# Attention ahead of two MLPs: weights divided and transposed one step later

**Profiler page.** How to read it: one execution, slowest core, us unless ns; L and a number is a source line. 1 busy time by engine, 2 the same in 40 slices (tenths; PEclk the granted TensorE clock), 3 DMA queues, 4 the chain that set the end, 5 groups by cost and what they waited for, 6 DMA issues and landing times.

```text
span 1571.1 us, 29186 instructions
## 1 busy us (share of the span) xinstructions
PE 1537.3 (98%) x10808; PEld 1357.8 (86%) x10808; DVE 761.3 (48%) x1418; ACT 647.3 (41%) x1362; POOL 614.4 (39%) x629
## 2 busy tenths in 40 slices
PE   6979999999999999999999999999999999999999
PEld 3548889898989889898999989898988898989898
DVE  4774545445454544446444534444534544544343
ACT  4665444444454544444433323333323333323232
POOL 1336434434343434434454434433433433432222
PEclk9989999999999999999999999999999999999999
DMA  9982212212121212112336456547456546544642
GB/s 378 401 311 68 97 54 77 73 56 90 37 96 30 84 53 82 67 63 102 129 136 261 156 231 221 210 163 286 166 202 246 204 169 261 193 195 177 232 182 106
DMA packets 63082, 249.24 MB, mean 159 GB/s; under 512 B 5392, under 2 KB 22800, under 8 KB 46864
## 3 DMA queue, kind: packets, MB, share of 16 engines
q1 hardware_dynamic: 62992, 248.01, 41.9%
HBM read 200.28 MB, written 47.71 MB: 158 GB/s over the span
## 4 chain that ended last, share of the span: by engine, by line
PE 92%; DVE 4%; ACT 2%; issue 1%; DMA 1%; POOL 0%; SPq 0%; DVEq 0%; ACTq 0%
PE ps L1548 25%; PE ps L1526 22%; PE ps L1163 19%; PE ps L1176 18%; PE ps L220 3%; PE ps L129 1%; DVE max L686 1%; PE ps L834 1%; PE ps L845 1%; PE ps L801 0%; DVE sum L724 0%; DVE a L716 0%; PE ps L154 0%; DVE max L713 0%; PE ps L775 0%
## 5 line engine op out<-in xcount | busy, mean ns | idle before, releaser
L1548 PE MATMUL ps<-w_down,h_part 128*128 128x512 f32 x1728 | 428.7, 393 | 0.0
L1365 POOL TENSOR_TENSOR h_part<-c,h_part 128x384 fp32r<-128x384 f32 x192 | 210.2, 1099 | 470.1 <-ACT h_part L1394 470.1
L1526 PE MATMUL ps<-x,w_up 128*128 128x384 f32 x2016 | 383.2, 336 | 0.3 <-issue 0.2
L1548 PEld LDWEIGHTS ps<-w_down,h_part 128*128 128x128 f32 x1728 | 321.5, 188 | 58.3
L1526 PEld LDWEIGHTS ps<-x,w_up 128*128 128x128 f32 x2016 | 357.4, 188 | 16.6 <-issue 1.0
L1163 PEld LDWEIGHTS ps<-h_part,w_rest 128*128 128x128 f32 x2304 | 313.3, 188 | 54.8 <-issue 50.0
L1163 PE MATMUL ps<-h_part,w_rest 128*128 128x288 f32 x2304 | 346.4, 299 | 1.5 <-DVE y_out L1119 1.4
L1176 PE MATMUL ps<-a_part,m_part 128*128 128x288 f32 x2304 | 337.9, 295 | 5.7 <-DVE hid L1127 3.7
L1176 PEld LDWEIGHTS ps<-a_part,m_part 128*128 128x128 f32 x2304 | 315.4, 188 | 10.2 <-DVE hid L1127 5.0
L1046 POOL TENSOR_TENSOR h_part<-hid,h_part 128x288 fp32r<-128x288 f32 x192 | 160.5, 836 | 359.9 <-ACT h_part L1084 359.9
L1127 DVE TENSOR_TENSOR hid<-hid,ps 128x288 f32<-128x288 f32 x192 | 86.4, 450 | 283.0 <-ACT hid L1082 283.0
(11 more groups left out here) (93 smaller groups left out, 955.9 us busy)
## 6 DMA issues: line engine op xcount, KB each, us to landing
w_up<-w2d SPq DMA_DIRECT2D x48, 1792.0 KB, 7.2
w_down<-w2d SPq DMA_DIRECT2D x48, 1024.0 KB, 7.4
w2d<-ring SPq DMA_DIRECT2D x56, 256.0 KB, 2.0
k<-kT SPq DMA_DIRECT2D x8, 1152.0 KB, 11.5
q<-qT SPq DMA_DIRECT2D x8, 1152.0 KB, 11.7
yT<-y_out SPq DMA_DIRECT2D x16, 576.0 KB, 3.0
x_raw<-yT SPq DMA_DIRECT2D x6, 1536.0 KB, 10.4
v<-v SPq DMA_DIRECT2D x8, 1024.0 KB, 12.2
```

Of the source, the lines that this page charges most:

```text
L1365: nc.gpsimd.tensor_tensor(part[:, 1, :], c[:, k, :], part[:, 0, :].bitcast(F32), ALU.subtract).then_inc(h_lo, 1)
L1526: last = nc.tensor.matmul(bank(pair, j), W.tile(pair, j, w, k), xin.x[turn][:, j, x, k, :], start=(k == 0 and q == 0), stop=(k == 1 and q ...
L1548: last = nc.tensor.matmul(ps[:, t, :], h_part[:, pair % 2, k, h, at:at + P], W.down[:, pair % 2, f, w * BANK:w * BANK + BANK], start=(pair ...
```

**Old kernel.**

| quantity | value |
|---|---|
| time, median of 3 runs | 1571.76 us (1571.1 to 1573.29) |
| profiled execution, its own time | 1572.93 us |
| its span in the trace | 1571.1 us |
| TensorE (PE) busy | 1537.3 us, 98% |
| VectorE (DVE) busy | 761.3 us, 48% |
| ScalarE (ACT) busy | 647.3 us, 41% |
| GpSimd (POOL) busy | 614.4 us, 39% |
| DMA, mean over the span | 159 GB/s |
| first MLP product starts at | 112.24 us |

**Reference program.**

```python
def sm_attn(qq, kk, vv):
    s = scale * np.matmul(qq, kk.transpose(0, 1, 3, 2))
    s = s - np.max(s, axis=-1, keepdims=True)
    a = np.exp(s)
    a = a / (np.sum(a, axis=-1, keepdims=True) + 1e-09)
    return np.matmul(a, vv)
p_packed = sm_attn(p, k, v)
out = sm_attn(q, p_packed, p_packed)
...
rms = np.sqrt(np.mean(x * x, axis=-1, keepdims=True) + 1e-06)
xn = x / rms * rms_g
g = xn @ w_gate
silu = g * (1.0 / (1.0 + np.exp(-g)))
x = silu * (xn @ w_val) @ w_out
h = x @ w_in
return (h * (1.0 / (1.0 + np.exp(-1.702 * h)))) @ w_out2
```

**Patch.** The back of batch b is spread over up to three steps. Exponentials go to one of two buffers by batch; the sums, one common epsilon addition and one reciprocal for all chunks, the division, the transposes and the copies run in steps b to b+2, with three buffers of the transposed weights. The copies of scores use other PSUM banks for each half, and the order of the work changes on every engine. In the last step, both first chunks of the folded weights are formed, and the scale of the first half is refined and applied on GpSimd. The first half's raw weights come by a GpSimd copy, not from memory. The loads of w_gv are issued behind the last q. Sums and division of the last batch move into the first MLP half.

```diff
-    T2_BANKS = (0, 2, 2)
-    T1_BANKS = (7, 3, 4)
+    T2_BANKS = (2, 0, 3)
+    T1_BANKS = (7, 5, 6)
...
-    X0_AT = {B - 5: (0, 1), B - 4: (2, 3)}
-    SUM0_AT, SCALE0_AT = B - 3, B - 2
-
-    M0_AT = {B - 2: 0, B - 1: 1}
+    X0_AT = {B - 6: (0, 1), B - 5: (2, 3)}
+    SUM0_AT = B - 4
...
-        step(4, (0,))
-        step(5, (1, 2))
-        step(6, (3, 4))
-        step(7, (5,))
+        step(4)
+        step(5, (0, 1))
+        step(6, (2, 3))
+        step(7, (4, 5))
...
+    def back_sum(dve, b, j):
+        cs, n = unit2(j)
+        if b == 0 and j == 0:
+            dve.wait_ge(sum2_set, 1)
+        dve.wait_ge(exp2_done, NU * b + j + 1)
+        at = slice(cs[0], cs[-1] + 1)
+        e = a2[b % 2][0:n, at, :].rearrange("p c (h k) -> p (c h) k", k=NP)
+        nc.vector.tensor_reduce(sum2[0:n, at, :].rearrange("p c h -> p (c h)"), e, AX.X,
+                                ALU.add).then_inc(sum2_done, 1)
+
+    def back_inverse(dve, i, sums, at):
+
+        if i > 0:
+
+            dve.wait_ge(a2_done[1], min(i, B - 1))
+        dve.wait_ge(sum2_done, sums)
+        nc.vector.tensor_scalar(sum2e[:, at, :], sum2[:, at, :], ATT_EPS, None, ALU.add).then_inc(sum2e_done, 1)
+        dve.wait_ge(sum2e_done, i + 1)
+        nc.vector.reciprocal(inv2[:, at, :], sum2e[:, at, :]).then_inc(inv2_done, 1)
...
         front_pkg(0)
         for b in range(B):
-            if b == B - 1:
-                scale.split_lo(pool, 0, 0)
-            for j in range(NU):
-                quotient(b, j)
             if b + 1 < B:
                 front_pkg(b + 1)
+            else:
+                scale.refine(pool, nc.gpsimd, 0)
+                scale.scale(pool, nc.gpsimd, 0, 0)
+                scale.split_lo(pool, 0, 0)
+            if b >= 1:
+                quotient(pool, b - 1, NU - 1, b)
+            if b == 1:
+
+                pool.wait_ge(aT_done[0], 1)
+                pool.wait_ge(aT_done[1], 1)
+                nc.gpsimd.tensor_copy(s.a_raw[:, 0, :, :], aT[0][:, :, 0:HALF]).then_inc(s.a_in[0], 16)
+            if b + 1 < B:
+                quotient(pool, b, 0, b)
+                quotient(pool, b, 1, b)
...
         def step(b):
+            if b == B - 1:
+                scale.inverse(dve, 0)
+            back_sub(b, 0)
             if b + 1 < B:
                 front_inverse(b + 1)
+            if b >= 1:
+                back_sum(dve, b - 1, NU - 1)
             if b == B - 1:
-                scale.refine(dve, nc.vector, 0)
-                scale.scale(dve, nc.vector, 0, 0)
-            back_sub(b, 0)
+                back_inverse(dve, b, NU * b, slice(NC - 1, NC))
             back_sub(b, 1)
             if b == B - 1:
-                chunk_lo(M0_AT[b])
-            back_sum(b, 0)
+
+                back_sub(b, 2)
+                chunk_lo(0)
+                chunk_lo(1)
+                return
+            if b == SUM0_AT:
+                scale.mean(dve, 0, ps[SS0_BANK])
+            front_pk(b + 1)
+            back_sum(dve, b, 0)
+            back_sum(dve, b, 1)
+            back_inverse(dve, b, NU * b + 2, slice(0, NC))
             if b + 2 < B:
                 front_max(b + 2)
...
             back_sub(b, 2)
-            back_sum(b, 1)
-            back_sum(b, 2)
-            if b == B - 2:
-                chunk_lo(M0_AT[b])
...
+            if b == B - 1:
+                pe.wait_ge(s.pkg_in, 16)
+                folded.up(pe, 0, 0, M0_BANKS[0])
+
+                pe.wait_ge(sub2_done, NU * b + 2)
+                folded.up(pe, 0, 1, M0_BANKS[1])
+                pe.wait_ge(aT_done[NU - 1], b - 1)
+                t2(b - 1, NU - 1)
...
-    FRESH = Slots(start=2, chunk={0: 2, 1: 3, 4: 4, 6: 5}, x=(2, 3), total=5, inverse=6, refine=7, scale=8, split=9)
+    FRESH = Slots(start=2, chunk={0: 2, 2: 3, 5: 4, 7: 5}, x=(3, 4), total=6, inverse=8, refine=9, scale=9, split=10)
...
+    SUMS_AT = {3: 0, 4: 1}
+    QUOTIENT_AT = {5: 0, 6: 1, 7: 2}
     LATE_AT = {8: (0, 1), 9: (2,)}
```

More of the change, by code:

```diff
@@ L31 @@
 Left = namedtuple("Left", "down copy_act copy_dve store all_read y_read products_read")
-Late = namedtuple("Late", "transpose copy store scores_read copied")
+Late = namedtuple("Late", "sums quotient transpose copy store scores_read copied")
 class Map:
@@ L419, in attention @@
-    k1, = s.map.row(s.map.SECOND, ("k1", [P, G, S], F32))
+        ("pkg", [P, 2, G, NP], F32), ("a2_odd", [P, NC, NE * P], F32))
+    k1, a1 = s.map.row(s.map.SECOND, ("k1", [P, G, S], F32), ("a1", [P, NE, S], F32))
     v1, = s.map.row(s.map.SECOND + 16 * KB, ("v1", [P, NC, G * P], F32))
-    q1, = s.map.row(s.map.SECOND + 32 * KB, ("q1", [P, G, S], F32))
+    q1, a2_even = s.map.row(s.map.SECOND + 32 * KB, ("q1", [P, G, S], F32), ("a2_even", [P, NC, NE * P], F32))
     q_sb, k_sb, v_sb = (q0, q1), (k0, k1), (v0, v1)
-    (a2, ident, max1, bias1, sum1, sum1e, inv1, max2, sum2, sum2e, inv2, aT0) = s.map.row(
-        s.map.RAW, ("a2", [P, NC, NE * P], F32), ("ident", [P, P], F32), ("max1", [P, NE], F32),
+    (aT0, ident, max1, bias1, sum1, sum1e, inv1, max2, sum2, sum2e, inv2) = s.map.row(
+        s.map.RAW, ("aT0", [P, NE, S], F32), ("ident", [P, P], F32), ("max1", [P, NE], F32),
@@ L426, in attention @@
         ("bias1", [P, NE], F32), ("sum1", [P, NE], F32), ("sum1e", [P, NE], F32), ("inv1", [P, NE], F32),
         ("max2", [P, NC, H], F32), ("sum2", [P, NC, H], F32), ("sum2e", [P, NC, H], F32),
-        ("inv2", [P, NC, H], F32), ("aT0", [P, NE, S], F32))
-    aT1, = s.map.row(s.map.Y, ("aT1", [P, NE, S], F32))
-    aT = (aT0, aT1)
+        ("inv2", [P, NC, H], F32))
+    aT1, aT2 = s.map.row(s.map.Y - 256, ("aT1", [P, NE, S], F32), ("aT2", [P, NE, S], F32))
+    aT, a2 = (aT0, aT1, aT2), (a2_even, a2_odd)
@@ L448, in attention @@
+    M0_BANKS = ([ps[5], ps[6]], [ps[7], ps[1]])
+    X0_AT = {B - 6: (0, 1), B - 5: (2, 3)}
+    SUM0_AT = B - 4
     q_in, k_in, v_in, v_in_rest, p_in = two("q_in"), two("k_in"), two("v_in"), two("v_in_rest"), two("p_in")
@@ L455, in attention @@
     max2_done, sub2_done, exp2_done = sem("max2_done"), sem("sub2_done"), sem("exp2_done")
-    sum2_done, sum2e_done, inv2_done = sem("sum2_done"), sem("sum2e_done"), sem("inv2_done")
+    sum2_set, sum2_done, sum2e_done, inv2_done = sem("sum2_set"), sem("sum2_done"), sem("sum2e_done"), sem("inv2_done")
     a2_done = [sem(f"a2_done{j}") for j in range(NU)]
-    t2_done, aT_done = sem("t2_done"), sem("aT_done")
+    t2_done = [sem(f"t2_done{j}") for j in range(NU)]
+    aT_done = [sem(f"aT_done{j}") for j in range(NU)]
     def chunk(c):
@@ L492, in store_aT @@
         def store_aT(b):
-            sp.wait_ge(aT_done, NU * b + NU)
-            sp.dma_start(aTd[b, :, :, :], aT[b % 2][:, :, :]).then_inc(s.a_stored[b % 2], 16)
+            for j in range(NU):
+                sp.wait_ge(aT_done[j], b + 1)
+            sp.dma_start(aTd[b, :, :, :], aT[b % 3][:, :, :]).then_inc(s.a_stored[b % 3], 16)
         def step(b, chunks=()):
@@ L499, in step @@
                 load_q(b + 2)
-            if b >= 1:
-                store_aT(b - 1)
+            if b >= 2:
+                store_aT(b - 2)
+            if b + 3 < B:
+                sp.wait_ge(p1_done, b + 2)
+                load_v(b + 3)
             if b + 4 < B:
@@ L504, in step @@
                 load_kp(b + 4)
-            if b + 3 < B:
-                sp.wait_ge(p1_done, b + 2)
-                load_v(b + 3)
             for c in chunks:
@@ L527, in sync @@
         step(0)
+        sp.wait_ge(s.pk_stored[0], 16)
+        sp.dma_start(s.pk_c[:, :, :], pkd[0, :, :, :]).then_inc(s.pk_in, 16)
+        sp.wait_ge(s.pkg_stored[0], 16)
+        sp.dma_start(s.pk_g[:, :, :], pkgd[0, :, :, :]).then_inc(s.pkg_in, 16)
         step(1)
[L530 to L534, removed]
@@ new lines, in sync @@
+        step(4)
+        step(5, (0, 1))
+        step(6, (2, 3))
+        step(7, (4, 5))
+    def store_last(sp):
+        for b in (B - 2, B - 1):
+            for j in range(NU):
+                sp.wait_ge(aT_done[j], b + 1)
+            sp.dma_start(aTd[b, :, :, :], aT[b % 3][:, :, :]).then_inc(s.a_stored[b % 3], 16)
+    def back_sum(dve, b, j):
[7 more added lines that the diff above has]
+                                ALU.add).then_inc(sum2_done, 1)
@@ new lines, in back_inverse, with quotient @@
+    def back_inverse(dve, i, sums, at):
[5 more added lines that the diff above has]
+        nc.vector.reciprocal(inv2[:, at, :], sum2e[:, at, :]).then_inc(inv2_done, 1)
+    def quotient(pool, b, j, i):
+        cs, n = unit2(j)
+        pool.wait_ge(inv2_done, i + 1)
+        e = a2[b % 2][0:n, cs[0]:cs[-1] + 1, :].rearrange("p c (h k) -> p (c h) k", k=NP)
+        r = inv2[0:n, cs[0]:cs[-1] + 1, :].rearrange("p c h -> p (c h)")
+        nc.gpsimd.tensor_tensor(e, e, r.unsqueeze(2).broadcast_to([n, len(cs) * H, NP]),
+                                ALU.mult).then_inc(a2_done[j], 1)
@@ L548, in gpsimd, with last_sums, last_quotient @@
+    def last_sums(dve, part):
+        if part == 0:
```

(150 more changed lines are left out.)

29 lines of the change are left out of this document (10 added, 19 removed).

**Predicted.** VectorE was taken to bound the attention steps, TensorE the kernel from the first MLP half on. Plain steps minus 2 us, extra-product steps minus 1.5, last two minus 5.5, first half plus 1: minus 8, about 1563.5 us, range 1556.5 to 1571.

**After the run.** The edit hardly moved the run time (+0.23%).

The changed kernel took 1576.14 us (median of 20 executions, 1574.28 to 1580.09), the kernel before 1573.09 us (20 executions, 1571.10 to 1574.29). The ratio is 1.0023, 95% interval 1.0017 to 1.0030: slower by about 3 us, where 8 us less had been forecast. The profiled execution took 1576.52 us; its span is 1574.7 us.

What follows compares the result with a forecast made beforehand.

Steps and rivals of the forecast that it cites:

- the last two steps: Last two attention steps: from 26.5 us to 21 us, between their TensorE work (18.62 us) and now, minus 5.5 us.
- the first half: First MLP half, busy 57.02 of 60.80 us: gets late sums and divisions and a tighter scale chain, plus 1 us.
- three plain steps, 0 to 2: Plain attention steps: from 9.80 us to about 9.1 us, minus 0.7 us for each of three, minus 2 us together.
- three steps with extra products, 3 to 5: The three attention steps with extra products: minus 1.5 us together.
- VectorE holds the steps, and spreading the work frees it: Attention steps: the kernel waits for VectorE, busy 8.79 of 9.80 us in a plain step; division, transpose, copy move one step later.
- Plain steps come down by 0.7 us each, to 9.1, with 8.5 us of TensorE work as the floor: Plain attention steps: 9.80 us falls to about 9.1; TensorE's work stays, so 8.5 us is the floor.
- The DMA share is at 1.01, so shorter steps could come to wait for loads: Attention steps: with DMA share already 1.01, shorter steps could wait for loads, so the whole gap was not taken.
- The strongest way to the other side is a stall of the first half and the GpSimd scale chain, at 1576 us: First MLP half: late sums, divisions and GpSimd scale chain cost more than steps gain, near 1576 us; slower by over 0.2%: 0.14.

**Why the prediction was wrong.**

**Main cause.** The change was forecast to save 8 us by taking latency out of the eight attention steps, and cost 3. The saving was lost mostly because TensorE's own instructions came late. They arrive in 16 KB packets, which the profile counts on the same 16 DMA engines as the loads of q, k and v, and these are fully occupied there (share 1.02). In the changed kernel TensorE stood still for 4.33 and 2.17 us in the middle of groups of matmuls, and went on 1.39 and 1.34 us after such a packet had ended. With half of q, k and v left out from batch 2 on it took 1569.51 us, 6.6 us less, and the pauses shrank to 1.31 and 0.59 us; the kernel before gained nothing from the same cut (1572.73 us, ratio 1.0005). So with fewer loads the change is 3.0 us faster than the kernel before (ratio 0.9981), and with all of them 3.0 us slower (1.0023). That the pauses belong to the instruction stream and not to the data is shown by useless transposes put at its start: the pauses moved to other places of the program, all on one grid of about 125.5 matmuls.

The Trainium skill, page "Runtime: NRT & Kernel Launch", section "Instruction fetch mechanics", says that instructions come in blocks of 16 KiB, 256 instructions, and calls the cost of a block boundary mostly hidden. The grid agrees with the first: 125.5 matmuls with their weight loads are 251 instructions, and waits add a few. The second holds for most boundaries here, since of the 11 packets up to the first MLP product of the changed kernel two came with a pause, but not for these two, of 4.33 and 2.17 us.

**The second cause.** Between 8 us less and 3 us more lie 11 us. By the run with half of the loads, late instructions and the lower clock behind them are 6.6 of these. The other 4.4 are in the last two steps and the first MLP half, which were to give 4.5 us and gave 0.15: from step 6 to the 16th pair of gate and value products (a half has twelve) it took 86.21 us before and 86.06 behind the change.

**What the pauses cost beyond themselves.** Steps 0 to 3 took 41.98 us with half the loads and 47.83 with all: 5.85 us, of which 4.60 are the pauses. Behind the first pause TensorE's clock was lower: 16 score matmuls there took 1.22 us, and with half the loads 0.72; the granted clock of the stretch was 0.92 and 1.00, that is 1.2 GHz for a part of it and 2.4 GHz throughout. No run takes the remaining 1.25 us apart. The prediction had no term for the clock.

**Point by point.** The terms of the sum beside what the traces show, in us against the kernel before. The forecast's last two steps end at 112.24 us, which is where the second pair of gate and value products of the MLP starts (the first starts at 105.64 us); so they are measured to the second pair, and the first half from there to the 16th pair. A step is counted from its first score matmul.

| term | forecast | changed | changed, half of the loads |
|---|---|---|---|
| start to step 0 | 0 | -1.64 | -2.17 |
| three plain steps, 0 to 2 | -2 | +4.70 | +0.43 |
| three steps with extra products, 3 to 5 | -1.5 | +0.55 | -2.08 |
| the last two steps | -5.5 | +0.70 | +1.27 |
| the first half | +1 | -0.85 | -0.80 |

With half of the loads the start and steps 0 to 5 together give 3.82 us, where 3.5 had been forecast; 2.17 of it are the start, which had no term.

- *VectorE holds the steps, and spreading the work frees it:* right in the main. VectorE's work in steps 0 to 3 fell from 33.90 to 30.81 us. One epsilon addition of 185 ns replaced three, and the wait of 2.3 us for the scaled product in step 6 is now 0.4 us.
- *Plain steps come down by 0.7 us each, to 9.1, with 8.5 us of TensorE work as the floor:* this step failed. A floor from busy time takes it that the engine always has an instruction to run. Step 0 did come down, from 10.48 to 8.53 us. Step 1 had been 9.79 us and took 14.83: TensorE reached the place of the first pause in its stream 2.5 us earlier than in the kernel before, and the block behind it came 2.3 us later. Two groups of square products, 1.3 us, also moved from step 4 to the steps before it.
- *The DMA share is at 1.01, so shorter steps could come to wait for loads:* the crowding was seen, but as a wait for operands, for which some of the gain was held back. No matmul waited for k, v or q there. What waited was the stream itself.
- *The last two steps come down by 5.5 us:* this step failed too, and not by the late instructions, since with half of the loads they are 1.27 us longer than in the kernel before. Step 6 went from 12.78 to 9.54 us, in part because the forming of a chunk of the folded weights, 1.0 us, left it. But from the start of step 7 to the first product it took 13.59 us, not 8.11. Before, VectorE's sums of the last batch stood between the first and the second pair; now both first chunks and the scale chain stand ahead of the first pair: TensorE waits 3.11 us there, behind the split of the scaled weights and the last division of batch 6, both on GpSimd.
- *The first half pays 1 us:* the waits were mis-sized. From the second pair on the half is 0.85 us shorter, since the sums no longer stand there, but from the fourth pair to the 16th it is 3.10 us longer. TensorE waits 1.30 us for a chunk that comes one pair later and 1.60 us for the split that does. With the places of chunks, squares and scale among the pairs put back as before, these waits went and the twelve pairs took 48.04 us, not 50.76, but the kernel took 1575.67 us, hardly less, since a chunk then lengthened the first pairs by 1.7 us.
- New waits: TensorE waits 5.0 us in steps 0 to 6 for the exponential of the next scores, whose maxima now stand behind this step's sums on VectorE. Putting the maxima first cut this to 1.9 us and cost more elsewhere: 1578.23 us, with 11.9 us of waits for GpSimd's divisions.
- *The strongest way to the other side is a stall of the first half and the GpSimd scale chain, at 1576 us:* both parts are there, but with half of the loads the same kernel with the same stalls was faster than the kernel before. They cut the gain to 3 us; they did not turn it. That its 1576 us fits the measured time is luck.

What stays open is why a packet starts late at one boundary and in time at the next. The changed order of the loads (v ahead of k) is a candidate that no run tests apart from the shorter steps. The boundary that cost 4.33 us showed no pause when 24 transposes had shifted the stream, though TensorE passed it only 1.38 us after the packet's end. That kernel ran from 1566.8 to 1578.8 us; that such differences hang on how the packets fall is likely but not shown, since one execution of it was profiled.

**What to carry to other kernels.**

Where DMA is full and TensorE runs many short matmuls, count the instruction stream as one more load with a deadline: a step's floor by busy time can't be reached if its instructions don't arrive. An idle time put down to "issue" in the middle of a group without waits is the sign; compare its end with the instruction queue's packets, and test it by leaving out bytes in both kernels. Not every such idle time is one: the kernel before has 1.01 us of "issue" at 115.06 us, and the last packet had ended 16.4 us earlier. A change that shortens steps is best sized together with the traffic that those steps share, and a long pause is to be charged with the lower clock behind it, as behind the 4.33 us here.

**What was not expected of the hardware.**

- One late 16 KB packet stopped TensorE for up to 4.33 us; in 13 such pauses (0.38 us and more) of seven kernels TensorE went on 1.23 to 1.57 us after the packet's end.
- 24 useless transposes at the start, while TensorE waited for its first load, went with a kernel 5 us faster (1571.10 against 1576.14 us): the first 32 scores took 1.20 us instead of 2.17, and the late blocks fell elsewhere. With 64, which last beyond that load, it took 1576.28 us.
